# Late attention units one in 4.25 groups of products instead of one in 5.75

## The edit

The 64 later units begin one in 34/8 = 4.25 groups instead of one in 46/8 = 5.75. The gap of ten groups comes before unit 28 instead of unit 21: group 133 was the first after it, and now it is 132. The last unit begins at group 280 instead of 375, and its last product by the values stands in the slot of a virtual unit 66: group 295 instead of 394. The rest of the kernel is as it was.

```diff
-HOLE, HOLE_WIDTH = 21, 10
+HOLE, HOLE_WIDTH = 28, 10
...
 def slot_base(n):
-    return 46 * n // 8 + 3 + (HOLE_WIDTH if n >= HOLE else 0)
+    return 34 * n // 8 + 3 + (HOLE_WIDTH if n >= HOLE else 0)
```

## The computation

```python
scores = scale * q @ k.T                         # per batch and head
keep = is_sink | ((rel >= 0) & (rel < window))
a = softmax(np.where(keep, scores, -1e9))        # + 1e-09 in the divisor
x = a @ v                                        # -> (1536, 512)
h = x @ w_in                                     # 512 -> 2048
y = (h * sigmoid(1.702 * h)) @ w_out             # 2048 -> 512
out = (sigmoid(y @ w_gate) * (y @ w_val)) @ w_out2   # 512 -> 1536 -> 512
```

## The kernel as it stood

| | us |
|---|---|
| median of 3 runs (678.24 to 679.37) | 679.13 |
| profiled execution, its span | 680.7, 678.9 |
| busy TensorE | 663.9 (98%) |
| busy VectorE | 374.6 (55%) |
| busy ScalarE | 366.9 (54%) |
| busy GpSimd | 395.4 (58%) |
| TensorE share of the chain that ended last | 89% |

### Profiler output for the unedited kernel

One profiled execution on the slowest core, in us unless ns is written; L12 is line 12 of the kernel. 1 busy time (PEld: TensorE's weight loads), 2 busy tenths in 40 slices (PEclk: granted clock), 3 DMA queues, 4 the chain that ended last, 5 costly groups with the idle time before them and its releaser, 6 DMA issues.

```text
span 678.9 us, 10823 instructions
## 1 busy us (share of the span) xinstructions
PE 663.9 (98%) x3562; PEld 550.0 (81%) x3562; DVE 374.6 (55%) x979; ACT 366.9 (54%) x750; POOL 395.4 (58%) x483
## 2 busy tenths in 40 slices
PE   7798999999999999999999999999999999999998
PEld 6687888888788888888888888888888888888886
DVE  7688455766445447555565542233686676545322
ACT  5698556665555456556666454344355445453431
POOL 6487456667654567665557337566708566548550
PEclk9989999999999999999999999999999999999999
DMA  6624342333232432335241212221001110223301
GB/s 181 203 79 148 143 140 94 118 116 99 105 125 94 136 98 89 114 109 187 94 141 63 93 63 94 93 94 63 31 32 63 63 62 32 94 94 124 113 12 63
DMA packets 24664, 67.13 MB, mean 99 GB/s; under 512 B 3712, under 2 KB 3712, under 8 KB 24608
## 3 DMA queue, kind: packets, MB, share of 16 engines
q1 hardware_dynamic: 24288, 65.91, 28.9%
q10 hardware_dynamic: 320, 0.52, 0.3%
HBM read 63.28 MB, written 3.15 MB: 98 GB/s over the span
## 4 chain that ended last, share of the span: by engine, by line
PE 89%; DVE 1%; ACT 0%; issue 0%; ACTq 0%
PE ps L1264 22%; PE ps L1266 22%; PE ps L1265 22%; PE ps L1347 5%; PE ps L1349 5%; PE ps L1348 5%; PE ps L1249 1%; PE ps L1251 1%; PE ps L1250 1%; PE ps L1214 1%; PE ps L1213 1%; PE ps L1223 1%; PE ps L1224 1%; PE ps L1258 1%; PE ps L1222 0%
## 5 line engine op out<-in xcount | busy, mean ns | idle before, releaser
L593 POOL TENSOR_TENSOR w_lo<-w_raw,w_hi 128x256 fp32r<-128x256 f32 x312 | 244.0, 813 | 162.2 <-ACT w_hi L659 138.3
L1264 PE MATMUL ps<-x_hi,w_hi 128*128 128x512 f32 (+2 forms) x340 | 136.8, 402 | 0.4 <-DVE x_lo L1074 0.4
L1266 PE MATMUL ps<-x_hi,w_lo 128*128 128x512 f32 (+2 forms) x340 | 131.9, 388 | 0.0
L1265 PE MATMUL ps<-x_lo,w_hi 128*128 128x512 f32 (+2 forms) x340 | 131.7, 387 | 0.0
L1066 DVE TENSOR_TENSOR g_lo<-g_raw,g_hi 128x512 fp32r<-128x512 f32 x76 | 64.9, 858 | 75.0 <-ACT g_hi L703 74.5
L659 ACT ACTIVATE w_hi<-w_raw 128x1024 fp32r<-128x1024 f32 x66 | 69.8, 1057 | 50.5 <-PE ps L1266 43.4
L608 POOL TENSOR_TENSOR w_lo<-w_raw,w_hi 128x256 fp32r<-128x256 f32 x77 | 61.8, 839 | 47.5 <-ACT w_hi L671 47.4
L995 DVE SCALAR_TENSOR_TENSOR g_raw<-g_raw,ps 128x512 f32<-128x512 f32 x60 | 41.2, 687 | 67.0 <-ACT g_raw L749 56.5
L1264 PE MATMUL ps<-g_hi,w_hi 128*128 128x512 f32 x192 | 78.0, 406 | 0.0
L1266 PE MATMUL ps<-g_hi,w_lo 128*128 128x512 f32 x192 | 75.2, 392 | 0.0
L1265 PE MATMUL ps<-g_lo,w_hi 128*128 128x512 f32 x192 | 75.1, 391 | 0.0
(11 more groups left out here) (143 smaller groups left out, 1364.0 us busy)
## 6 DMA issues: line engine op xcount, KB each, us to landing
w_raw<-in_w SPq DMA_DIRECT2D x78, 512.0 KB, 3.3
q_raw<-in_q_t SPq DMA_DIRECT2D x48, 128.0 KB, 3.5
w_raw<-in_w_joint SPq DMA_DIRECT2D x12, 512.0 KB, 3.2
k_raw<-in_k_t SPq DMA_DIRECT2D x44, 128.0 KB, 3.4
v_raw<-in_v_t SPq DMA_DIRECT2D x12, 256.0 KB, 3.6
out_x<-spare_hi SPq DMA_DIRECT2D x8, 256.0 KB, 2.2
out_x<-g_raw SPq DMA_DIRECT2D x4, 256.0 KB, 6.0
k_raw<-in_k_t ACTq DMA_DIRECT2D x4, 128.0 KB, 3.4
```

The costliest lines, as they stand in the source:

```text
L593: pool.tensor_tensor(w_lo[:, slot, at:at + part], w_raw[:, slot, at:at + part], w_hi[:, slot, at:at + part].bitcast(F32), ALU.subtract).th ...
L1264: pe.matmul(ps[:, bank, to], hi, act_hi, start=first, stop=False, skip_group_check=True)
L1265: pe.matmul(ps[:, bank, to], hi, act_lo, start=False, stop=False, skip_group_check=True)
L1266: return pe.matmul(ps[:, bank, to], lo, act_hi, start=False, stop=last, skip_group_check=True)
```

## A guess before measuring

TensorE was taken to set the pace, with no product added or dropped. From 679.1 us, -0.3 for pitch and +0.1 for waiting gave 678.9 us, range 677.0 to 680.8.

## Timing with the edit

Change in run time: +0.54%.

| | before | after |
|---|---|---|
| median, 4 runs each (us) | 679.25 | 682.90 (682.16 to 683.24) |
| ratio, 95% interval | | 1.0054 [1.0036, 1.0071] |
| profiled execution, its span | 680.7, 678.9 | 683.2, 681.4 |
| busy TensorE | 663.9 (98%) | 664.9 (98%) |
| busy VectorE, ScalarE, GpSimd | 374.6, 366.9, 395.4 | 376.5, 367.6, 398.3 |

The kernel became slower by 3.65 us by the medians, and by 2.5 us by the two profiled spans. No engine's busy time grew by more than 2.9 us, and TensorE's by 1.0.

What follows compares the result with a forecast made beforehand.

Steps and rivals of the forecast that it cites:

- What can grow is waiting: At the transposes: window for probabilities to leave their single bank shrinks to 2.8 us plus small products, against 2.5 needed; +0.1 us.
- What can shrink is the pitch: TensorE's product groups: 0.69 us amid attention, 0.68 without; about 100 fall quiet, 1.0 us possible, a third taken, -0.3 us.
- No wait that the early end could remove: Units end well before the third chunk, but the trace shows no wait there to remove; no gain counted.
- The strongest way to slower: Sink probabilities join each fourth unit's window; transposes wait about 0.15 us at 16 places, 681.3 us; slower by over 0.2%: 0.23.

## Review

### Why the prediction was wrong

It forecast 678.9 us, no change that counts, within 677.0 to 680.8. Measured were 682.90 us with 679.25 before, ratio 1.0054 [1.0036, 1.0071].

**The main cause.** Four units of attention sum into one bank, and the next four may not begin until ScalarE has copied the bank and VectorE has taken the remainder. Measured from the product that follows the four, that hand-over ended after 1.9 to 4.1 us, in both kernels, according to what stood ahead of the copy in ScalarE's queue (at the longest, 0.82 us idle until a product was ready to be squashed, the squash of 0.60 us and a weight split of 1.05 us). The schedule left it 4.65 to 4.69 us before and 3.28 to 3.32 us after. So at five places TensorE, the engine that sets the pace, stood still: 2.6 us in the trace. Two runs show it from both sides. With the old spacing of the units and only this window narrowed from 6 groups of products to 4 (3.04 to 3.07 us), the kernel took 682.93 us with 679.88 before. With the new spacing, the window left narrow and only ScalarE's copy moved ahead of that queue, it took 680.16 us with 679.88 before, ratio 0.9999 [0.9989, 1.0008].

**"What can grow is waiting": the step that failed.** The prediction looked for one narrowing window, the one in which the probabilities leave their bank before the next transposes, and gave it +0.1 us. It measured 0.35 us. The window of the output bank, which has the same form (one bank, a copy by ScalarE, a remainder by VectorE, then TensorE again), was not in the sum, and it waited 2.6 us. It could have been sized from the trace of before: the longest hand-over, 4.07 us, against 4 groups of 0.69 us, 2.76 us, plus the small products in between. Done that way for the narrow window at the old spacing it gave 3.2 us, and that run's median rose by 3.05.

**"What can shrink is the pitch": right, but taken too small.** The prediction saw that groups without attention take 0.68 us instead of 0.69, and that some 100 groups would fall quiet; it took -0.3 us of a possible -1.0. In the changed kernel the loop (from the first feed-forward product to the last copy of the second chunk's y) less its waits is 0.7 us shorter than before (344.6 against 345.3), and between 344.5 and 344.7 us in all four other kernels with the new spacing. The quiet did bring it. Take only the 512-column matmuls that follow another directly, and number them all from the loop's first: over numbers 840 to 1170, where almost only the kernel before still has attention, their mean distance fell from 230.8 to 226.9 ns, about 0.9 us over the 240 such distances. Over the first 840, where both kernels have attention, it rose from 230.9 to 231.3 ns, which takes back 0.2 us. With the old spacing and the narrow window the distance was 230.1 ns in both stretches, so that there the loop less the waits was shorter too, 344.6 us, without any more quiet; the cause of that was not found.

**"No wait that the early end could remove": right.** The prediction gave nothing for the units' earlier end, since the trace of before showed but one wait in the late attention, 0.4 us for the split of y. That wait stayed 0.4 us, and from the last copy of the second chunk's y on all seven traces agree within 0.11 us.

**The strongest way to slower** named 681.3 us, through 0.15 us of waiting at the transposes at each of 16 places. Slower came, but through the weighing, 0.12 to 0.90 us at each of five places.

**What the window does not explain.** Widening it at the new spacing took the time only from 3.65 to 1.7 us above before. There ScalarE waited for queries and keys (5.8 us in all), and the transposes waited 1.7 us for probabilities queued behind that. With the loads issued two units earlier as well, the transposes waited 0.5 us and 1.3 us above before were left. Loads issued early without the wider window left 2.7 us. The new spacing does not cost these 1.7 and 1.3 us in itself, since with ScalarE's copy ahead it cost nothing that the interval shows. Both kernels with the wide window have about 1.0 us more of waits at a score and a product than that one (1.6 against 0.6 us); whether the later weighing itself causes these was not tried. The change also moved the gap of ten groups, from unit 21 to unit 28. That was not tried alone, but it does not explain the loss: the slow kernel with the old spacing has the gap at its old place, and the one with the copy ahead has it at the new.

**What stays open.** The traces' loops differ by 2.3 us between before and after, which is what the parts add up to (2.6 at the weighing, 0.35 at the transposes, -0.7 of pitch); the medians differ by 3.65; the interval of the ratio, 2.4 to 4.8 us, reaches down nearly to the former. For the kernel with the new spacing and only the window widened it is the other way, 2.2 us in the loop and 1.7 by the medians. One traced execution each cannot settle such halves of a microsecond, since the start ahead of the loop alone varied from 62.8 to 64.5 us between the traces.

### What to carry to other kernels

When the spacing of interleaved work changes, list every buffer with one slot that the pacing engine writes again, and for each take from the trace the longest hand-over and set it against the new distance; the mean use of the helper engines (54 to 58% here) says nothing of it. If a hand-over does not fit, look first at what stands ahead of it in the helper's queue: here, moving one copy ahead by a group (680.16 us) was worth more than widening the window by two (681.55 us); part of what had stood ahead of the copy was an idle wait, 0.82 us at the place shown. Read waits from the distance of starts, since the modelled ends of pipelined matmuls hide part of each: 0.90 us by distance was listed as 0.73, and 0.30 not at all.

### What the runs showed of the hardware that was not expected

At the same granted clock, 1.00 in the windows read, a 512-column matmul followed the last after 0.230 us amid attention and 0.227 us without it (groups of 0.69 and 0.68 us). What costs these 3 ns was not tried.
